# Attention products in the four quarters of TensorE's array, with a PSUM bank for each chunk, in a fused attention and two-layer MoE kernel

## The chip, the cores and the metric

The kernel runs on one core of a Trainium2 chip. The metric is the device time of one execution, in microseconds; 0.2% (about 3.5 us) is what a measurement of this kernel can tell from no change.

## What is computed

Three stages on 4608 tokens (8 batches of 576) of width 512, all fp32. The attention is local: 8 heads of 64 dimensions, and each chunk of 64 tokens attends to itself alone. The products of the change are the two matmuls of the first function.

```python
def _attn_ref(q, k, v):
    q_c = q.reshape(B, H, nc, chunk, D)          # chunk = 64, D = 64
    scores = scale * np.matmul(q_c, k_c.transpose(0, 1, 2, 4, 3))
    scores = scores - np.max(scores, axis=-1, keepdims=True)
    attn = np.exp(scores)
    attn = attn / (np.sum(attn, axis=-1, keepdims=True) + 1e-09)
    return np.matmul(attn, v_c).reshape(B, H, S, D)

def _moe_ref(x, w_gate, w_val, w_out):           # 512 -> 1536 -> 512
    g = x @ w_gate
    silu = g * (1.0 / (1.0 + np.exp(-g)))
    return silu * (x @ w_val) @ w_out
# _moe2_ref: the same with other weights, on x / sqrt(mean(x*x) + 1e-06) * rms_g
```

## The kernel before

**Tiles.** Tokens are worked in tiles of 512: nine of them, one "odd" tile and four pairs. The two layers' large products split each fp32 operand into a high and a low part of type fp32r (x_hi and x_lo, h_hi and h_lo, and so on) and run three passes (high x high, high x low, low x high); a pair of tiles is multiplied by a scheme of seven products in place of eight. A block is one pair with one of 12 slices of the inner width: seven steps i of `up` (L659, six matmuls of 128x128 on 512 columns), each followed by a step of `down` (L690, three matmuls). There are 96 blocks n, 12 for each pair and 48 for each layer. The weights' sums and parts are made on the way ("preps": GpSimd adds, ScalarE takes the high part, VectorE and GpSimd the low one) and kept in DRAM.

**Units.** Attention works in 36 units of 128 tokens, that is two chunks of 64, with all eight heads. For one unit: the scores (L595, tile names att, up_b or dn_a for the bank), row maximum and subtraction on VectorE (`center`, L796 and L798), exponential on ScalarE (L1033), sum, reciprocal and multiplication on VectorE (`divide`, L804 to L811; GpSimd multiplies for the first three units), four transposes on TensorE (L605), a copy to SBUF on ScalarE (`turn`, L1040), the products with the values (L614), and a copy of the outcome to the next stage's input on ScalarE (`keep_x`, L1056; for units 0 to 3 L1046, then the low part on VectorE, L816). Queries and keys of a unit lie with the head's dimensions of both chunks on 128 partitions. To keep the chunks apart, the keys come from DRAM with zeros: for each head a matrix of 128x128 with the two chunks' keys on its diagonal, 512 KB a unit. One matmul then gives both chunks' scores for a head: 128 rows of contraction, 64 rows of output (the even heads in the upper, the odd ones in the lower half of the partitions), 128 columns. `turn` writes the transposed weights into the diagonal blocks of the same buffer (kp), so that the value product is of the same form. Scores, transposes and outcome of a unit use one PSUM bank in turn; consecutive units alternate between two.

**Order.** Each engine runs one list, written out by hand, and engines wait for each other by semaphores. Units 0 to 3 come first, alone. Units 4 to 11 run within the odd tile's stage of layer 0, one in each slice f: up products (L700), scores of one unit, up products, transposes of the unit before, down products (L720), its value product. Units 12 to 35 run in the blocks of the first three pairs, eight in each pair, one a block from its second on. There `unit_steps(n, i, at)` names the unit whose place `at` steps after its start falls on step i of block n: scores at 0, center 1, exponential 3, divide 5, transposes 7, turn 8, value product 10, keep 11. Since a unit starts every 7 steps, the transposes of a unit and the scores of the next one meet in one step; the scores stand first. Even blocks carry the VectorE, ScalarE and GpSimd work on the hidden layer of two blocks (`h_s1` and so on, L863 to L885), odd ones don't. All DMAs are issued on the SP queue; keys, queries and values of a unit are loaded when the buffer's last user is through.

Of the kernel before, what the change touches and what calls it, by code (L numbers as in the profile page):

```python
# [4 lines left out]
P = 128  # L5
# [114 lines left out]
def build(nc, q_in, k_in, v_in, wu_in, wd_in, rms_g_in, out):  # L120
# [7 lines left out]
    with ctx:  # L128
# [53 lines left out]
        kp_bufs = [by_head(a) for a in [kp0[:, :], kp1[:, :], kp2[:, :]] + [e[:, 1024:2048] for e in early]]  # L182
# [19 lines left out]
        def unit_ps(u):  # L202
            if u < UNITS:
                return (att_ps[0], up_ps[1], att_ps[1], dn_ps[0])[u]
            return (att_ps[0], up_ps[1] if u < EARLY else att_ps[1])[u % 2]
# [92 lines left out]
        each = lambda a: a.unsqueeze(2).to_broadcast([P, HEADS, CHUNK])  # L298

# [45 lines left out]
        def _(sp):  # L345
# [105 lines left out]
            def load_qk(u):  # L451
                b, gone = qk_of(u), before(u, qk_of)
                for what in "qk":
                    if gone is not None:
                        sp.wait_ge(transposed if what == "q" else pv_done, gone + 1)
                    if what == "q":
                        sp.dma_start(q_bufs[b], q_in[u, :, :]).then_inc(qk_loaded[b], 16)
                    else:
                        sp.dma_start(kp_bufs[b].rearrange("p h n -> p (h n)"), k_in[u, :, :]).then_inc(qk_loaded[b], 16)
# [123 lines left out]
        def _(pe):  # L583
            pe.wait_ge(consts_ready, 3)

            def scores(u):
                b, ps = qk_of(u), unit_ps(u)
                pe.wait_ge(qk_loaded[b], 32 * QK_NTH[u])
                if u >= UNITS + 2:
                    pe.wait_ge(xraw_done, u - 2 - UNITS + 1)  # L590
                if u == EARLY + 1:
                    pe.wait_ge(odd_staged, KC)
                for h in range(HEADS):
                    rows, cols = slice(CHUNK * (h % 2), CHUNK * (h % 2 + 1)), slice(P * (h // 2), P * (h // 2 + 1))
                    mm = pe.matmul(ps[rows, cols], q_bufs[b][:, CHUNK * h:CHUNK * (h + 1)], kp_bufs[b][:, h, :], start=True, stop=True)  # L595
                mm.then_inc(scores_done, 1)

            def transposes(u):
# [3 lines left out]
                else:  # L602
                    pe.wait_ge(probs_ready, u - POOL_PRODUCTS + 1)
                for m in range(HEAD_PAIRS):
                    mm = pe.transpose(ps[:, m * P:(m + 1) * P], probs[:, m * P:(m + 1) * P], ident[:, :])  # L605
                mm.then_inc(transposed, 1)

            def weighted(u):
                v_sb, probs_t, ps = v_bufs[v_of(u)], kp_bufs[qk_of(u)], unit_ps(u)
                pe.wait_ge(probs_t_ready, u + 1)  # L610
                pe.wait_ge(v_loaded[v_of(u)], 16 * V_NTH[u])
                for h in range(HEADS):
                    rows, cols = slice(CHUNK * (h % 2), CHUNK * (h % 2 + 1)), slice(P * (h // 2), P * (h // 2 + 1))
                    mm = pe.matmul(ps[rows, cols], v_sb[:, CHUNK * h:CHUNK * (h + 1)], probs_t[:, h, :], start=True, stop=True)  # L614
# [139 lines left out]
            for n in range(BLOCKS):  # L754
                for i in range(7):
# [36 lines left out]
        def _(dve):  # L792
            def center(u):
                b, ps = qk_of(u), unit_ps(u)
                dve.wait_ge(scores_done, u + 1)
                dve.tensor_reduce(row_max[:, b, :], by_head(ps[:, :]), AX.X, ALU.max).then_inc(max_done, 1)  # L796
                dve.wait_ge(max_done, u + 1)
                dve.tensor_tensor(by_head(q_bufs[b]), by_head(ps[:, :]), each(row_max[:, b, :]), ALU.subtract).then_inc(centered, 1)  # L798
# [14 lines left out]
            def odd_x_low(u):  # L813
                cols = slice(u * P, (u + 1) * P)
                dve.wait_ge(odd_x_hi, u + 1)
                dve.tensor_tensor(x_lo[:, 5:7, :, cols].rearrange("p j c n -> p (j c) n"),  # L816
                                  unit_ps(u)[:, :].rearrange("p (k n) -> p k n", k=KC),
                                  x_hi[:, 5:7, :, cols].bitcast(fp32).rearrange("p j c n -> p (j c) n"), ALU.subtract).then_inc(odd_x_lo, 1)
# [207 lines left out]
        def _(act):  # L1026
# [8 lines left out]
            def turn(u):  # L1035
                probs_t, ps = kp_bufs[qk_of(u)], unit_ps(u)
                act.wait_ge(transposed, u + 1)
                for c in range(2):
                    rows = slice(CHUNK * c, CHUNK * (c + 1))
# [464 lines left out]
```

## Time and profile before

| what | value |
|---|---|
| median of 3 runs | 1772.09 us |
| lowest and highest | 1771.79, 1773.88 us |
| the profiled execution | 1774.0 us |
| its span, from first to last instruction | 1772.2 us |
| TensorE busy | 1709.0 us, 96% |
| VectorE, ScalarE, GpSimd busy | 70%, 50%, 55% |
| moved by DMA | 464.04 MB, 262 GB/s in the mean |

The rows below are from one profiled execution. In them PE is TensorE, PEld its weight loads, DVE VectorE, ACT ScalarE, POOL GpSimd, SP the queue that issues DMAs. L595 is a line of the kernel before. A matmul of fp32 operands leaves two records, an fp32 transpose one, a matmul of fp32r operands one. The end of a matmul is modelled, and records overlap, so distances between starts are the better measure. PEclk is the granted TensorE clock as a share of 2.4 GHz.

### The profile page before, as it was taken

Reading aid. Unit: us, or ns where it says so; the run is one execution under the profiler, and the core shown is the slowest. Engines: PE = TensorE matmul, PEld = TensorE weight load, DVE = VectorE, ACT = ScalarE, POOL = GpSimd, SP = SyncE. Lnnn points to the kernel's source line nnn. Section 1 sums busy time; section 2 is a strip of 40 time slices with the busy share of each in tenths; the row PEclk is TensorE's granted clock in tenths of the full one; section 3 lists DMA queues with packets and bytes.
Section 4 is the critical chain, followed back from the end, with each engine's and each line's share of the span. In section 5 each row is a group of like instructions: output and inputs, shape, how many; then the busy total and the mean of one; then the engine's idle time right before and its main releaser. Section 6 shows DMA issues by size and latency. Waiting matters only on the chain.

```text
span 1772.2 us, 24330 instructions
## 1 busy us (share of the span) xinstructions
PE 1709.0 (96%) x8227; PEld 1376.9 (78%) x8227; DVE 1244.6 (70%) x1604; ACT 883.6 (50%) x1399; POOL 972.7 (55%) x826
## 2 busy tenths in 40 slices
PE   7898999999999999999999999999999999999999
PEld 6676778778877887777777777787878787888787
DVE  5445677777768767778787787877787777766711
ACT  5664566546665566545445534543444344433311
POOL 3447656754548444776768785755475547523200
PEclk9999999999999999999999999999999999999999
DMA  8999998689977999689887987575557556755662
GB/s 313 372 324 318 324 323 299 219 299 338 312 266 243 331 313 297 215 302 325 275 279 247 354 257 260 205 269 185 191 212 263 185 195 202 247 189 188 228 228 85
DMA packets 265179, 464.04 MB, mean 262 GB/s; under 512 B 14560, under 2 KB 125152, under 8 KB 263904
## 3 DMA queue, kind: packets, MB, share of 16 engines
q1 hardware_dynamic: 265056, 462.48, 76.3%
q8 instruction: 67, 1.10, 0.3%
q14 instruction: 56, 0.46, 0.1%
HBM read 368.05 MB, written 94.37 MB: 261 GB/s over the span
## 4 chain that ended last, share of the span: by engine, by line
PE 55%; DVE 13%; issue 7%; DMA 3%; POOL 1%; SPq 0%; ACT 0%; DVEq 0%
PE up_b L659 14%; PE up_e L659 9%; PE up_a L659 8%; PE dn_b L690 7%; PE dn_e L690 5%; PE dn_a L690 5%; DVE acc L901 3%; DVE h_lo L885 3%; DMA prep_raw<-wu_in 2%; PE up_e L700 2%; DVE h_sum L869 2%; PE up_a L700 2%; DVE xraw L916 1%; PE att L614 1%; PE att L595 1%
## 5 line engine op out<-in xcount | busy, mean ns | idle before, releaser
L659 PE MATMUL up_b<-x_hi,wu 128*128 128x512 f32 x1152 | 407.2, 394 | 3.1 <-DVE h_even L852 1.9
L659 PE MATMUL up_e<-x_hi,wu 128*128 128x512 f32 x768 | 271.1, 394 | 1.4 <-POOL x_lo L1350 1.4
L659 PE MATMUL up_a<-x_hi,wu 128*128 128x512 f32 x768 | 267.7, 389 | 2.4 <-DMA wu<-wu_kept 2.4
L659 PEld LDWEIGHTS up_b<-x_hi,wu 128*128 128x128 f32 x1152 | 216.7, 188 | 57.7 <-DVE h_even L852 4.9
L690 PE MATMUL dn_b<-h_hi,wd 128*128 128x512 f32 x576 | 225.7, 392 | 6.5 <-DVE h_lo L885 6.2
L901 DVE TENSOR_TENSOR acc<-dn_b,acc 128x512 f32<-128x512 f32 x256 | 175.4, 685 | 74.2 <-PE dn_b L690 73.5
L659 PE MATMUL up_b<-x_lo,wu 128*128 128x512 f32 x576 | 225.1, 391 | 0.0
L1374 POOL TENSOR_TENSOR h_lo<-h_even,h_hi 128x512 fp32r<-128x512 f32 x48 | 65.0, 1354 | 264.9 <-ACT h_hi L1147 264.9
L901 DVE TENSOR_TENSOR acc<-dn_e,acc 128x512 f32<-128x512 f32 x176 | 120.4, 684 | 120.9 <-PE dn_e L690 120.8
L1355 POOL TENSOR_TENSOR h_even<-gate,h_even 128x512 f32<-128x512 f32 x96 | 139.4, 1461 | 75.8 <-DVE h_even L857 61.1
L690 PE MATMUL dn_e<-h_hi,wd 128*128 128x512 f32 x384 | 152.5, 397 | 19.2 <-DVE h_lo L885 19.0
L659 PEld LDWEIGHTS up_a<-x_hi,wu 128*128 128x128 f32 x768 | 144.1, 188 | 32.7 <-DMA wu<-wu_kept 2.8
L659 PEld LDWEIGHTS up_e<-x_hi,wu 128*128 128x128 f32 x768 | 144.2, 188 | 32.0 <-issue 2.3
L1130 ACT ACTIVATE gate<-up_b 128x512 f32<-128x512 f32 x96 | 57.3, 597 | 209.7 <-PE up_b L659 209.5
L885 DVE TENSOR_TENSOR h_lo<-h_sum,h_hi 128x512 fp32r<-128x512 f32 x144 | 159.0, 1130 | 1.3 <-POOL h_sum L1368 1.3
L659 PE MATMUL up_e<-x_lo,wu 128*128 128x512 f32 x384 | 149.6, 389 | 0.0
L1147 ACT ACTIVATE h_hi<-h_sum 128x512 fp32r<-128x512 f32 x192 | 120.2, 626 | 58.7 <-DVE h_sum L869 50.6
L690 PE MATMUL dn_a<-h_hi,wd 128*128 128x512 f32 x384 | 149.4, 389 | 0.0
L659 PE MATMUL up_a<-x_lo,wu 128*128 128x512 f32 x384 | 149.4, 389 | 0.0
L690 PEld LDWEIGHTS dn_b<-h_hi,wd 128*128 128x128 f32 x576 | 108.2, 188 | 35.2 <-issue 9.0
L1076 ACT ACTIVATE prep<-prep_raw 128x512 fp32r<-128x512 f32 x108 | 66.5, 625 | 127.0 <-POOL prep_raw L1319 72.7
L659 PEld LDWEIGHTS up_b<-x_lo,wu 128*128 128x128 f32 x576 | 108.4, 188 | 21.3
(192 smaller groups left out, 3673.7 us busy)
## 6 DMA issues: line engine op xcount, KB each, us to landing
wu<-wu_kept SPq DMA_DIRECT2D x96, 1024.0 KB, 6.1
wu<-wu_kept SPq DMA_DIRECT2D x96, 768.0 KB, 7.9
wd<-wd_kept SPq DMA_DIRECT2D x108, 512.0 KB, 5.4
wd<-wd_kept SPq DMA_DIRECT2D x96, 384.0 KB, 6.9
wu_kept<-prep SPq DMA_DIRECT2D x96, 256.0 KB, 2.9
prep_raw<-wu_in SPq DMA_DIRECT2D x72, 256.0 KB, 6.9
kp<-k_in SPq DMA_DIRECT2D x30, 512.0 KB, 6.2
wu_kept<-ow SPq DMA_DIRECT2D x12, 1024.0 KB, 6.3
```

The costliest lines, as they stand in the source:

```text
L595: mm = pe.matmul(ps[rows, cols], q_bufs[b][:, CHUNK * h:CHUNK * (h + 1)], kp_bufs[b][:, h, :], start=True, stop=True)
L659: mm = pe.matmul(up_ps[BANK_OF[i]][:, :], wu[:, slot, c, wp, W_AT[i], :], (x_hi, x_lo)[xp][:, i, c, :], start=OPENS[i] and c == 0 and z == ...
L690: mm = pe.matmul(dn_ps[BANK_OF[j]][:, :], wd[:, slot, wp, W_AT[j], :], (h_hi, h_lo)[hp][:, j, :], start=OPENS[j] and z == 0, stop=z == 2, ...
L700: mm = pe.matmul(to[:, :], ow[:, slot, k % 2, wp, BLOCK_AT[of], :], (x_hi, x_lo)[xp][:, xi, k % 2, :], start=k == 0 and z == 0, stop=k == ...
L869: dve.tensor_tensor(h_sum[:, 1, :], h_buf(2 * g, 0), h_buf(2 * g + 1, 0), ALU.add).then_inc(h_sum_dve, 1)
L885: dve.tensor_tensor(h_lo[:, j, :], of, h_hi[:, j, :].bitcast(fp32), ALU.subtract).then_inc(h_lo_dve, 1)
L901: dve.tensor_tensor(to, dn_ps[of][:, :], to, ALU.add).then_inc(acc_done, 1)
L1076: act.activation(hi, raw, ACT.Copy).then_inc(prep_hi, 1)
L1130: act.activation(gate[:, t, :], up_ps[t][:, :], ACT.Silu).then_inc(silu_done, 1)
L1147: act.activation(h_hi[:, j, :], of, ACT.Copy).then_inc(h_hi_done, 1)
L1355: pool.tensor_tensor(h_buf(n, t), gate[:, t, :], h_buf(n, t), ALU.mult).then_inc(h_pool, 1)
L1374: pool.tensor_tensor(h_lo[:, j, :], of, h_hi[:, j, :].bitcast(fp32), ALU.subtract).then_inc(h_lo_pool, 1)
```

## The change

Keys come without zeros, 256 KB a unit. Each score and value product of a head becomes two, one for each chunk, of 64 rows of contraction, 64 of output and 64 columns: the chunk chooses the upper or lower half of the array's rows (the partitions of both operands), the head the half of its columns. A unit now has two PSUM banks, one for each chunk; the first half of each holds the scores, the second half the transposed weights and then the outcome. The first four units use all eight banks; units 4 to 11 share att_0 and up_b, units 12 to 35 att_0 and att_1. VectorE and ScalarE take each bank by itself: two maxima and two subtractions of half the size, two copies of 256 columns in `turn` (on 128 partitions, where they were 64 partitions by 512), two in `keep_x`. Because two units now meet in the same banks, waits are added: transposes wait for the keep of the unit before (and for the next unit's centring in the odd stage), `turn` and the value product for the next unit's centring. In the blocks the transposes go ahead of the next unit's scores, turn moves from step 8 to 9, the value product from 10 to 11, keep from 11 to 12.

The core of the diff:

```diff
-            return (att_ps[0], up_ps[1] if u < EARLY else att_ps[1])[u % 2]
+                return (att_ps, (up_ps[1], dn_ps[0]), (dn_ps[1], dn_ps[2]), (up_ps[0], up_ps[2]))[u]
+            return (att_ps[0], up_ps[1]) if u < EARLY else att_ps
+        follows = lambda u: u + 1 < ALL_UNITS and (u + 1 < EARLY or (u + 1 - EARLY) % (2 * UNITS) != 0)
...
             def scores(u):
+                if u > UNITS:
+                    pe.wait_ge(centered, u)
...
-                    mm = pe.matmul(ps[rows, cols], q_bufs[b][:, CHUNK * h:CHUNK * (h + 1)], kp_bufs[b][:, h, :], start=True, stop=True)
+                    for c in range(2):
+                        mm = pe.matmul(ps[c][of_chunk(h % 2), cols], q_bufs[b][of_chunk(c), CHUNK * h:CHUNK * (h + 1)],
+                                       kp_bufs[b][of_chunk(c), CHUNK * h:CHUNK * (h + 1)], start=True, stop=True)
...
             def transposes(u):
+                if UNITS <= u < EARLY - 1:
+                    pe.wait_ge(centered, u + 2)
+                if u > UNITS:
+                    pe.wait_ge(xraw_done, u - 1 - UNITS + 1)
...
             def weighted(u):
+                if u >= UNITS and follows(u):
+                    pe.wait_ge(centered, u + 2)
...
+                    for u in unit_steps(n, i, 7):
+                        transposes(u)
                     for u in unit_steps(n, i, 0):
                         scores(u)
-                    for u in unit_steps(n, i, 7):
-                        transposes(u)
-                    for u in unit_steps(n, i, 10):
+                    for u in unit_steps(n, i, 11):
                         weighted(u)
...
-                dve.tensor_reduce(row_max[:, b, :], by_head(ps[:, :]), AX.X, ALU.max).then_inc(max_done, 1)
+                for c in range(2):
+                    dve.tensor_reduce(top(c), unit_scores(u, c), AX.X, ALU.max).then_inc(max_done, 1)
...
             def turn(u):
+                if u >= UNITS and follows(u):
+                    act.wait_ge(centered, u + 2)
+                for part in range(2):
+                    copied = act.activation(probs_t[:, 256 * part:256 * (part + 1)], ps[part][:, 256:512], ACT.Copy)
...
-                    for u in unit_steps(n, i, 8):
+                    for u in unit_steps(n, i, 9):
                         turn(u)
-                    for u in unit_steps(n, i, 11):
+                    for u in unit_steps(n, i, 12):
                         keep_x(u)
```

On TensorE, where the transposes of unit 13 and the scores of unit 14 meet in block 3, the list before has the following (dn_e is a down step, up_e the next up step, qv holds unit 13's weights, kp and q the keys and queries of unit 14):

```order
L690 MATMUL dn_e<-h_lo,wd 128x512
L690 MATMUL dn_e<-h_hi,wd 128x512
L595 MATMUL att<-kp,q 64x128 [waits xraw_done,qk_loaded2]
L595 MATMUL att<-kp,q 64x128 x7
L605 MATMUL att<-ident,qv 128x128 [waits probs_ready]
L605 MATMUL att<-ident,qv 128x128 x3
L659 MATMUL up_e<-x_hi,wu 128x512 [waits val1_done]
```

and the list after has:

```order
L713 MATMUL dn_e<-h_lo,wd 128x512
L713 MATMUL dn_e<-h_hi,wd 128x512
L624 MATMUL att<-ident,qv 128x128 [waits xraw_done,probs_ready]
L624 MATMUL att<-ident,qv 128x128 x3
L608 MATMUL att<-kp,q 64x64 [waits xraw_done,centered,qk_loaded2]
L608 MATMUL att<-kp,q 64x64 x15
L682 MATMUL up_e<-x_hi,wu 128x512 [waits val1_done]
```

The transposes moved ahead of the scores, and 8 matmuls became 16 of half the columns. On ScalarE, in an even block, the list before has (L1040 is turn, the L1117 and L1153 copies serve the up and down banks, L1147 the hidden layer, L1130 is the SiLU, L1033 the next unit's exponential):

```order
L1147 ACTIVATE h_hi<-h_odd 128x512 [waits dn_done,h_dve]
L1040 ACTIVATE kp<-att 64x8x64 [waits transposed]
L1040 ACTIVATE kp<-att 64x8x64
L1117 ACTIVATE h_even<-up_b 128x512 [waits up_done]
L1153 ACTIVATE dn_b<-dn_a 128x512 [waits acc_done,dn_done]
L1147 ACTIVATE h_hi<-h_sum 128x512 [waits dn_done,h_sum_pool]
L1130 ACTIVATE gate<-up_a 128x512 [waits h_pool,up_done]
L1033 ACT_TABLE_LOAD
L1033 ACTIVATE qv<-qv 128x512 [waits centered]
```

and the list after has, with the turn at L1070:

```order
L1180 ACTIVATE h_hi<-h_odd 128x512 [waits dn_done,h_dve]
L1150 ACTIVATE h_even<-up_b 128x512 [waits up_done]
L1186 ACTIVATE dn_b<-dn_a 128x512 [waits acc_done,dn_done]
L1180 ACTIVATE h_hi<-h_sum 128x512 [waits dn_done,h_sum_pool]
L1070 ACTIVATE kp<-att 128x256 [waits centered,transposed]
L1070 ACTIVATE kp<-att 128x256
L1163 ACTIVATE gate<-up_a 128x512 [waits h_pool,up_done]
L1062 ACT_TABLE_LOAD
L1062 ACTIVATE qv<-qv 128x512 [waits centered]
```

The turn moved behind three copies, directly ahead of the SiLU, and waits for VectorE's centring too.

## Rows read from the trace of the kernel before

**Rows 1.** Page, busy time by engine: us, share of the span, instructions.
```profile
PE 1709.0 (96%) x8227; PEld 1376.9 (78%) x8227; DVE 1244.6 (70%) x1604; ACT 883.6 (50%) x1399; POOL 972.7 (55%) x826
```

**Rows 2.** Table by stretch: us, busy time of each engine, PEclk, DMA share, GB/s.
```profile
0.00:27.20 27.20, 16.81 (x145) 13.18 (x145) 13.85 (x26) 13.90 (x21) 5.23 (x12) 0.87 0.97 353
...
52.00:104.00 52.00, 47.05 (x287) 36.54 (x284) 25.14 (x41) 33.47 (x45) 22.95 (x33) 0.95 1.03 370
104.00:158.00 54.00, 47.81 (x261) 38.15 (x262) 25.83 (x33) 30.29 (x40) 32.63 (x37) 0.96 0.87 310
158.00:200.00 42.00, 38.23 (x179) 30.29 (x179) 25.34 (x22) 21.77 (x31) 31.11 (x25) 0.93 0.99 350
```

**Rows 3.** TensorE in order of time, around one unit: start, length, instructions merged.
```profile
213.82 0.39 PE L690 MATMUL dn_e<-h_hi,wd 128*128 128x512 f32 x1
214.14 1.09 PE L595 MATMUL att<-kp,q 128*64 128x128 f32 x16
215.16 0.66 PE L605 MATMUL att<-ident,qv 128*128 128x128 f32 x4
215.58 0.48 PE L659 MATMUL up_e<-x_hi,wu 128*128 128x512 f32 x1
...
221.93 1.09 PE L614 MATMUL att<-kp,qv 128*64 128x128 f32 x16
```

**Rows 4.** The same, what of the scores had started by 214.25 us.
```profile
214.14 0.33 PE L595 MATMUL att<-kp,q 128*64 128x128 f32 x2
```

**Rows 5.** Score and value products by form: shortest/median/longest ns, first and last start.
```profile
L595 PE MATMUL att<-kp,q x96: 272/273/323, 214.1 to 666.2; 128*64 128x128 f32 x96
...
L614 PE MATMUL att<-kp,qv x432: 272/273/421, 16.3 to 724.8; 128*64 128x128 f32 x144
```

**Rows 6.** TensorE in order of time, the second unit's scores at the start.
```profile
7.74 1.98 PE L595 MATMUL up_b<-kp,qv 128*64 128x128 f32 x16 [0.87 <-DMA kp<-k_in]
```

**Rows 7.** VectorE's subtraction and multiplication for unit 13; TensorE's transposes of unit 19.
```profile
204.67 0.69 DVE L798 TENSOR_TENSOR qv<-att,row_max 128x512 f32<-128x512 f32 x1
...
213.79 0.69 DVE L811 TENSOR_TENSOR qv<-qv,row_scale 128x512 f32<-128x512 f32 x1
...
317.65 0.66 PE L605 MATMUL att<-ident,qv 128*128 128x128 f32 x4 [0.33 <-DVE qv L811]
```

**Rows 8.** ScalarE in order of time, even block 2.
```profile
202.29 1.18 ACT L1040 ACTIVATE kp<-att 64x512 f32<-64x512 f32 x2
...
204.51 0.62 ACT L1147 ACTIVATE h_hi<-h_sum 128x512 fp32r<-128x512 f32 x1
205.03 0.59 ACT L1130 ACTIVATE gate<-up_a 128x512 f32<-128x512 f32 x1
...
209.03 0.57 ACT L1056 ACTIVATE xraw<-att 128x512 f32<-128x512 f32 x1
```

**Rows 9.** DMA issues, keys (units in kp): KB each, median us to landing.
```profile
kp<-k_in SPq DMA_DIRECT2D x30, 512.0 KB, 6.2
```

**Rows 10.** Waits: total us, times, longest; last, TensorE in order of time.
```profile
PE dn_e L690 <- DVE h_lo L885: 19.0, 20, 2.9
PE att L595 <- ACT xraw L1056: 8.5, 3, 3.5
PE up_a L700 <- POOL ow L1298: 5.9, 1, 5.9
...
POOL prep_raw L1313 <- DMA prep_raw<-wu_in: 35.3, 8, 7.9
...
196.06 0.50 PE L659 MATMUL up_a<-x_hi,wu 128*128 128x512 f32 x1 [2.36 <-DMA wu<-wu_kept]
```

**Rows 11.** Small VectorE and large ScalarE instruction, start of the span.
```profile
14.12 0.17 DVE L806 TENSOR_SCALAR row_sum<-row_sum 128x8 f32<-128x8 f32 x1
...
15.88 1.04 ACT L1062 ACTIVATE ow<-ow_raw 128x1024 fp32r<-128x1024 f32 x1
```

More of the change, by code:

```diff
@@ L181, in build @@
         v_bufs = [qv0[:, 512:1024], qv1[:, 512:1024], None] + [e[:, 512:1024] for e in early]
-        kp_bufs = [by_head(a) for a in [kp0[:, :], kp1[:, :], kp2[:, :]] + [e[:, 1024:2048] for e in early]]
+        kp_bufs = [kp0[:, 0:512], kp1[:, 0:512], kp2[:, 0:512]] + [e[:, 1024:1536] for e in early]
         xt = {1: halves(qv0[:, :]), 2: halves(qv1[:, :]), 5: halves(kp2[:, :])}
@@ L793, in center @@
             def center(u):
[L794 removed]
+                b = qk_of(u)
+                to = q_bufs[b].rearrange("p (m c n) -> p m c n", m=HEAD_PAIRS, c=2)
+                top = lambda c: row_max[:, b, HEAD_PAIRS * c:HEAD_PAIRS * (c + 1)]
                 dve.wait_ge(scores_done, u + 1)
[L796 to L798 removed]
+                for c in range(2):
+                    dve.tensor_reduce(top(c), unit_scores(u, c), AX.X, ALU.max).then_inc(max_done, 1)
+                dve.wait_ge(max_done, 2 * u + 1)
+                dve.tensor_tensor(to[:, :, 0, :], unit_scores(u, 0), each_pair(top(0)), ALU.subtract)
+                dve.wait_ge(max_done, 2 * u + 2)
+                dve.tensor_tensor(to[:, :, 1, :], unit_scores(u, 1), each_pair(top(1)), ALU.subtract).then_inc(centered, 1)
             def divide(u):
@@ L813, in odd_x_low @@
             def odd_x_low(u):
-                cols = slice(u * P, (u + 1) * P)
                 dve.wait_ge(odd_x_hi, u + 1)
-                dve.tensor_tensor(x_lo[:, 5:7, :, cols].rearrange("p j c n -> p (j c) n"),
-                                  unit_ps(u)[:, :].rearrange("p (k n) -> p k n", k=KC),
-                                  x_hi[:, 5:7, :, cols].bitcast(fp32).rearrange("p j c n -> p (j c) n"), ALU.subtract).then_inc(odd_x_lo, 1)
+                for c in range(2):
+                    cols = slice(u * P + c * CHUNK, u * P + (c + 1) * CHUNK)
+                    low = dve.tensor_tensor(x_lo[:, 5:7, :, cols].rearrange("p j c n -> p (j c) n"), unit_outcome(u, c),
+                                            x_hi[:, 5:7, :, cols].bitcast(fp32).rearrange("p j c n -> p (j c) n"), ALU.subtract)
+                low.then_inc(odd_x_lo, 1)
             def split_up_lo(f):
@@ L1055, in keep_x @@
                     act.wait_ge(x_lo_pool, 3 * pair)
-                act.activation(xraw[:, half, :, col * P:(col + 1) * P], unit_ps(u)[:, :].rearrange("p (k n) -> p k n", k=KC), ACT.Copy)\
-                   .then_inc(xraw_done, 1)
+                for c in range(2):
+                    cols = slice(col * P + c * CHUNK, col * P + (c + 1) * CHUNK)
+                    kept = act.activation(xraw[:, half, :, cols], unit_outcome(u, c), ACT.Copy)
+                kept.then_inc(xraw_done, 1)
             def split_up_hi(f):
@@ L1465, in chunks @@
         return np.ascontiguousarray(a.transpose(axes)).reshape(ALL_UNITS, P, 512)
-    def on_diagonal(a):
-        wide = np.zeros((ALL_UNITS, 2, CHUNK, HEADS, 2, CHUNK), a.dtype)
-        of = a.reshape(ALL_UNITS, 2, CHUNK, HEADS, CHUNK)
-        for c in range(2):
-            wide[:, c, :, :, c, :] = of[:, c]
-        return wide.reshape(ALL_UNITS, P, HEADS * P)
     def up_blocks(w_gate, w_val):
@@ L1487 @@
         "q_in": chunks(q, (0, 1, 5, 2, 3, 4)),
[L1488 removed]
+        "k_in": chunks(k, (0, 1, 5, 2, 3, 4)),
         "v_in": chunks(v, (0, 1, 4, 2, 3, 5)),
```

32 lines of the change are left out of this document (18 added, 14 removed).

## The prediction

> **What bounds the kernel now.** I read the page's busy shares first. TensorE is busy for 96% of the span, VectorE for 70% [rows 1]: time off TensorE's stream is time off the kernel, unless something else is late instead. Then the table by stage, for where this doesn't hold. The first 27.2 us (four units of attention alone) and the stretch up to about 200 us have the DMA engines at 0.87 to 1.03 of their time and TensorE idle in places; from 735 us on there is no attention left (the last value product starts by 724.8 [rows 5]). So the change can act in three places: the start, the stage of the odd tile up to 158 us, and the blocks from 158 to 735 us, in which 24 of the 36 units lie and TensorE is nearly always busy.
>
> Then TensorE's rows around one unit. A score product starts at 214.14 and the transposes behind it at 215.16; a value product at 221.93 has the same length [rows 3]. That is 1.02 us each, two for each unit. One product is 8 matmuls of 128 contraction rows, 64 output rows and 128 columns, in 16 records of the profile (two for each fp32 matmul). How they lie inside matters here. A transpose of 128 columns has one record, and its four start 0.11 us apart once they run: from 215.16 to the up product at 215.58 there are 0.42 us, of which the first takes 0.17 [rows 3]; that is 109 ns for 128 columns, alone on the array. 16 records at 109 ns would be 1.74 us. They take (1.09 - 0.27) / 15 = 54.5 ns each, from the length of the group and the 0.27 us of one record [rows 3, 5]. The first two of a group, seen alone, cover 0.33 us together, and the longest record of that group is 0.323 us: they start within 0.01 us of each other [rows 4, 5]. So the two column halves of the array already work side by side, each on a head of its own. In the first products, at the lower granted clock, the same 16 take 1.98 us [rows 6], twice as long: what limits them follows the array's clock, and is not the issue of instructions at its present rate.
>
> **The change part by part.** *The products.* Each matmul becomes two of 64x64x64, one for each chunk, on the upper and the lower half of the array's rows: 16 matmuls and 32 records in place of 16, each over 64 columns, so about 54.5 ns where it now is 109. Three prices. If all four quarters work side by side: 32 / 4 x 54.5 = 0.44 us a product, 0.43 less than the 16 x 54.5 = 0.87 of now. If only two do: 0.87, nothing gained. If they run one after the other: 1.74, a loss of 0.87. The entry and exit of a product (0.1 us on either side) is paid now too. I take the first: it is what the two halves do now, with the other split of the same array, operands from other partitions and another bank for the output. In the blocks that is 24 x 2 x 0.43 = 20.6 us.
>
> A rule speaks against it. In the Trainium skill, "TensorEngine Tiling (Array Packing)", section "Instruction Overhead", warns not to take the split out of a dimension that is already small, and "TensorE: Matmul & The Clock Gate", section "Back-to-back issue gap", gives some 60 cycles, about 25 ns, as the least distance of two matmuls of up to 64 columns. By that rule an estimate is 32 x 25 = 0.80 us a product, 0.07 less than now and 3.4 us in the blocks in place of 20.6. The pair that starts within 0.01 us [rows 4] doesn't agree with it, for records on different parts of the array.
>
> *Keys.* A unit's keys are 512 KB, half of them zeros [rows 9]; now 256 KB. In the first 158 us twelve units are loaded, 3.1 MB less, which at 353 to 370 GB/s [rows 2] is 8.7 us of transfers. Half of this lies before the first odd-tile product at 27.2 us: score products there wait for keys (0.87 us at 7.74 [rows 6]), and behind them stands a chain through VectorE and ScalarE, so I count 3 of 4.4 us. In the odd tile's stage TensorE stands still four times, 8.5 us in three waits for the copy of a unit's result, which stands behind a weight piece on ScalarE, and 5.9 for a weight's low part behind such a piece on GpSimd [rows 10]; those pieces wait for their loads, with the DMA engines full [rows 2, 10]. I count 4 of 4.3 us. TensorE's own gain of 16 x 0.43 = 6.9 us there goes into the same stalls, and counts nothing as long as the transfers end last; were it to count in full, it would be 7 more. Between 172 and 183 us three more units load 0.8 MB less ahead of the weight that TensorE awaits for 2.36 us until 196.06 [rows 10]: at 350 GB/s [rows 2] up to 2.2 us, I count 1.5.
>
> *Transposes ahead of the next scores.* In a block, unit u's transposes stood behind the scores of u+1 and now stand ahead of them, 1.02 us earlier. They wait for VectorE's multiplication. For unit 13 it runs from 213.79 to 214.48, and the scores started at 214.14 [rows 3, 7]: 0.34 us too late, and 0.05 from its end to a transpose, as at 317.65 [rows 7]. So 0.39 us of new idle time. It is the same, 0.34 to 0.35, for units 13, 15, 17 of each group of eight, nine in all; the eighth unit of a group already waits so (317.65), and for the even units the multiplication ends 1.0 us or more ahead. VectorE gets there in its own order from TensorE's up product of the step before, and no attention product lies between, so nothing of it shifts: 9 x 0.39 = 3.5 us. At worst the longer maximum below adds to each: 9 x 0.73 = 6.6.
>
> *One bank for each chunk.* Reading a bank in halves makes two instructions of one. VectorE's maximum and subtraction: 0.69 us at 512 elements [rows 7] and 0.17 at 8 [rows 11] put 256 at 0.43, so 4 x 0.43 = 1.72 in place of 1.38, 0.34 more a unit. ScalarE's turn becomes 2 x 0.37 in place of 1.18 us (0.59 at 512, 1.04 at 1024 [rows 8, 11]); keeping the result becomes 0.74 in place of 0.58. Cover: VectorE idles over a quarter of the span [rows 1], ScalarE half. I count zero; all of VectorE's part uncovered would be 24 x 0.34 = 8 us.
>
> *New waits on banks.* Since a unit's scores and its neighbour's outcome now share banks, ScalarE's turn waits until VectorE has centred the next unit. In odd blocks that is early. In even blocks VectorE's subtraction ends at 205.36 [rows 7], with the longer form 205.7, and the turn (moved one step later, behind the ScalarE copy of 204.51 [rows 8]) ends near 206.5. Queued behind it on ScalarE are the SiLU that ran at 205.03, the exponential, two splits and the copy of 209.03 [rows 8]; the value product behind one more up and down step would come at 204.73 - 0.43 + 2.05 = 206.35, plus the 0.43 and more that the unit's transposes may lose. So it meets its wait within a few tenths: I count zero, and 12 even blocks x 0.5 = 6 us at worst. The SP queue's load of keys for u+3 waits for a product one step later, about 2 us; behind it stands the weight load for the end of that block, which waits longer anyway.
>
> **The sum**, against the profiled execution's 1774.0 us: -3 - 4 - 1.5 - 20.6 + 3.5 = -25.6, 1748.4. That execution lies 1.9 us over the median of the three, so 1746.5.
>
> **Rivals.** *Two quarters at a time* (one row half after the other, or a least distance of 27 ns between records): the products cost what they do, the loads still gain and the new stalls still cost: -3 - 4 - 1.5 + 3.5 = -5, so 1767. For it: no row shows two row halves together. Against it: the two column halves [rows 4]. By the least distance in the skill's page it would be 1764. Chance 0.17.
> *Slower: records one after the other.* If a row half waits for the other, and the passes of one fp32 matmul follow each other, a product is 1.74 us: 48 x 0.87 = 42 us more in the blocks, in all 1774 + 42 - 5 - 2 = 1809. It decides from a product of about 0.97 us on, where 48 x 0.10 eats the 5 us that the loads leave. For it: 64 records need issuing, weights included, twice as many as now, and no row shows a rate above one in 27 ns kept up through a product. Against: the doubled time at the lower clock [rows 6] shows that issue isn't the limit yet. Chance 0.13.
> *Faster products, but the blocks wait for VectorE.* The waits that TensorE already has on VectorE's low parts (19.0 us [rows 10]) grow, and the turn in even blocks is late: 1746.5 + 8 + 6 = 1760. Chance 0.14 (within the forecast's sign).
> *The transfers bound less than I think*, TensorE's 6.9 us count too, and the low clock after each long stall goes: 1738. Chance 0.1.
>
> **How the numbers follow.** Forecast 1746.5, chance 0.46, its own range 1741 to 1754. The range for 8 in 10 takes in the last two rivals and the two-quarter case up to 1767: 1736 to 1767. A measurement tells about 0.2%, 3.5 us, from no change. Faster: 0.46 + 0.14 + 0.1 and half of the two-quarter case, 0.78; same 0.08; slower 0.14.
>
> **What would show it.** In the profile after: a score product from its first record to the next instruction at about 0.6 us in place of 1.02; if 1.0, the two-quarter rival; if 1.9, the slow one. Transposes of units 13, 15, 17 idle some 0.4 us behind VectorE's multiplication. The stalls before 158 us and the one at 196 shorter, the first odd-tile product near 24 us. ScalarE idle before the turn in even blocks. Wrong it would be if the product doesn't shrink, or if TensorE's stalls in the blocks grow by more than some 6 us.

## The result, and the profile after

The changed kernel takes 1758.03 us (median; 1754.57 to 1761.09), the kernel before 1772.44 beside it: a ratio of 0.9916, with an interval of 0.9903 to 0.9930. The forecast was 1746.5. So the sign and the main mechanism hold, and 14.4 us came where 25.6 were expected (the profiled executions, 1772.2 and 1757.6 us of span, differ by 14.6). The time lies outside the 1741 to 1754 of the forecast itself and within the 1736 to 1767 that took in the rivals.

TensorE's busy time, on the page of after; it fell by 22.1 us, with a seventh more instructions [rows 1]:

```profile
PE 1686.9 (96%) x9379; PEld 1359.2 (77%) x9379; DVE 1252.5 (71%) x1680; ACT 868.1 (49%) x1435; POOL 979.0 (56%) x826
```

The table by stretch of after, with the columns and stretches of [rows 2]:

```profile
52.00:104.00 52.00, 46.17 (x422) 35.91 (x422) 28.28 (x55) 33.12 (x51) 25.80 (x35) 0.93 1.01 356
104.00:158.00 54.00, 45.14 (x310) 35.67 (x309) 25.84 (x33) 26.22 (x41) 32.87 (x38) 0.94 0.85 299
```

From 52 to 158 us TensorE is busy 3.6 us less than before, in the same time: what the products saved there became idle time, and some of it went to a lower granted clock (0.93 and 0.94, where it was 0.95 and 0.96). The DMA engines are about as full as they were.

TensorE in order of time, after, at one unit of an even block (start, length, merged instructions). [rows 3] has the same groups in an odd block of before, with the scores ahead of the transposes:

```profile
195.03 0.40 PE L682 MATMUL up_a<-x_hi,wu 128*128 128x512 f32 x1
195.26 0.60 PE L624 MATMUL att<-ident,qv 128*128 128x128 f32 x4
195.79 0.69 PE L608 MATMUL att<-kp,qv 64*64 64x64 f32 x32
196.42 0.50 PE L682 MATMUL up_e<-x_hi,wu 128*128 128x512 f32 x1
```

The score product is 0.63 us up to the next instruction, where it was 1.02, with twice the records. How they lie shows where a product stands that writes two tiles by name, in the odd tile's stage (after, TensorE in order of time):

```profile
36.32 0.27 PE L608 MATMUL att<-kp,qv 64*64 64x64 f32 x1
36.32 0.27 PE L608 MATMUL up_b<-kp,qv 64*64 64x64 f32 x1
36.33 0.27 PE L608 MATMUL att<-kp,qv 64*64 64x64 f32 x1
36.34 0.27 PE L608 MATMUL up_b<-kp,qv 64*64 64x64 f32 x1
36.42 0.22 PE L608 MATMUL att<-kp,qv 64*64 64x64 f32 x1
...
36.48 0.22 PE L608 MATMUL att<-kp,qv 64*64 64x64 f32 x1
```

Four records start within 0.02 us of each other, by the order of the program one for each quarter; the next four come 0.06 us later once they run (36.42, 36.48). So four quarters work side by side.

The other side of the account is an odd block (after, TensorE in order of time; then VectorE's multiplication there):

```profile
408.85 0.39 PE L713 MATMUL dn_e<-h_hi,wd 128*128 128x512 f32 x1
409.57 0.65 PE L624 MATMUL att<-ident,qv 128*128 128x128 f32 x4 [0.33 <-DVE qv L839]
410.16 0.69 PE L608 MATMUL att<-kp,q 64*64 64x64 f32 x32
410.78 0.50 PE L682 MATMUL up_e<-x_hi,wu 128*128 128x512 f32 x1
```

```profile
408.82 0.69 DVE L839 TENSOR_TENSOR qv<-qv,row_scale 128x512 f32<-128x512 f32 x1
```

The transposes follow the down product by 0.72 us here; in the even block they follow the up product by 0.23. So 0.49 us are lost behind the multiplication, which ends at 409.51. The waits of after, by engine and releaser (total us, times, longest), against [rows 10]:

```profile
PE dn_e L713 <- DVE h_lo L914: 18.6, 20, 2.9
PE att L608 <- ACT xraw L1089: 9.7, 3, 3.9
PE up_a L723 <- POOL ow L1331: 6.9, 1, 6.9
...
PE att L624 <- DVE qv L839: 3.6, 9, 0.6
```

The first three were 19.0, 8.5 and 5.9. The stalls of the odd tile's stage (the second and third line) did not shrink, they grew.

To follow a gain through the kernel, compare the start of the same block in both traces. After is ahead by 2.9 us at the first odd-tile product, 0.5 at the second slice of that stage, 2.3 at block 2, 13.2 at block 36, behind the last unit, and 14.6 at the end. So the blocks from block 2 on gave 10.9 us, all that lies before them 2.3, and the last 1.4 came behind block 36.

### The profile page after: what moved, and what is told of

It is laid out like the page before. It is cut to its first block, busy times and chain, and to the rows that moved or that the text cites. A ratio compares the mean times of both kernels' runs of the same rounds, so it can differ in the third digit from the quotient of the medians.

```text
span 1757.6 us, 26808 instructions
## 1 busy us (share of the span) xinstructions
PE 1686.9 (96%) x9379; PEld 1359.2 (77%) x9379; DVE 1252.5 (71%) x1680; ACT 868.1 (49%) x1435; POOL 979.0 (56%) x826
## 4 chain that ended last, share of the span: by engine, by line
PE 54%; DVE 15%; issue 7%; DMA 2%; POOL 1%; SPq 0%; ACT 0%; DVEq 0%
PE up_b L682 13%; PE up_e L682 9%; PE up_a L682 8%; PE dn_b L713 7%; PE dn_e L713 5%; PE dn_a L713 5%; DVE acc L930 4%; DVE h_lo L914 4%; PE up_e L723 2%; DVE h_sum L898 2%; PE up_a L723 2%; DMA prep_raw<-wu_in 1%; DVE xraw L945 1%; DVE x_lo L871 1%; DVE kp L939 1%
## 5 line engine op out<-in xcount | busy, mean ns | idle before, releaser
L682 PE MATMUL up_e<-x_hi,wu 128*128 128x512 f32 x768 | 275.4, 399 | 2.0 <-POOL x_lo L1383 2.0
L713 PE MATMUL dn_e<-h_hi,wd 128*128 128x512 f32 x384 | 152.2, 396 | 18.9 <-DVE h_lo L914 18.6
```

The costliest lines, as they stand in the source:

```text
L682: mm = pe.matmul(up_ps[BANK_OF[i]][:, :], wu[:, slot, c, wp, W_AT[i], :], (x_hi, x_lo)[xp][:, i, c, :], start=OPENS[i] and c == 0 and z == ...
L713: mm = pe.matmul(dn_ps[BANK_OF[j]][:, :], wd[:, slot, wp, W_AT[j], :], (h_hi, h_lo)[hp][:, j, :], start=OPENS[j] and z == 0, stop=z == 2, ...
```

## The experiments

All ran on the chip beside the kernel before, whose median was 1771.5 to 1773.9 us. "Against after" is the difference of the ratios times 1772 us; with these intervals it is good to some 3.6 us.

| run | median us | ratio, interval | against after |
|---|---|---|---|
| after | 1758.03 | 0.9916, 0.9903 to 0.9930 | 0 |
| e1, wide keys | 1759.5 | 0.9924, 0.9909 to 0.9939 | +1.4 |
| e2, multiplication a step earlier | 1750.0 | 0.9866, 0.9850 to 0.9883 | -8.9 |
| e3, chunk outside head | 1772.11 | 0.9990, 0.9981 to 1.0000 | +13.1 |
| e4, keep ahead of the weight pieces | 1751.27 | 0.9878, 0.9863 to 0.9893 | -6.7 |
| e5, products of the odd stage twice | 1758.0 | 0.9918, 0.9903 to 0.9933 | +0.4 |
| e6, extra products at the start | 1756.51 | 0.9913, 0.9899 to 0.9926 | -0.5 |
| e7, e2 and e4 together | 1745.02 | 0.9848, 0.9835 to 0.9862 | -12.0 |
| e9, order back | 1750.35 | 0.9884, 0.9868 to 0.9899 | -5.7 |
| e11, e9 and e4 together | 1747.91 | 0.9862, 0.9848 to 0.9875 | -9.6 |
| e8, the kernel before with both edits of e7 | 1777.06 | 1.0026, 1.0016 to 1.0036 | |
| e12, the kernel before with the edit of e4 | 1770.34 | 0.9990, 0.9980 to 0.9999 | |

**e3: which quarters stand next to each other in the stream.**

```diff
-for h in range(HEADS):
-    for c in range(2):
+for c in range(2):
+    for h in range(HEADS):
         mm = pe.matmul(...)   # scores; the value product likewise
```

> The changed kernel with the loops over chunk and head exchanged in both products: the eight matmuls of one row half first, then the eight of the other, so that neighbours alternate between two quarters, not four. Same matmuls, same count. Theory: the gain is four quarters side by side, and matmuls start in program order; then a product goes from 0.63 us to about 1.07, and 48 of them in the blocks cost 48 x 0.43 = 20.6 us: 1778, above the kernel before. Rival: the gain comes from the shorter matmuls alone, or the queue finds the free row half by itself: 1758.

The same 16 matmuls on the same operands; neighbours now change only the column half, since the chunk (the row half) changes once, in the middle. TensorE in order of time, in the odd block shown above:

```profile
412.56 0.97 PE L608 MATMUL att<-kp,q 64*64 64x64 f32 x32
413.46 0.50 PE L682 MATMUL up_e<-x_hi,wu 128*128 128x512 f32 x1
```

0.90 us to the next instruction instead of 0.62 (1.07 was expected), and the kernel is back at the time of before (1778 was expected). So the gain is not in the size or the number of the matmuls, but in the order in which they are issued: four quarters in turn against two. One thing changes along with it: eight neighbours now write one bank, where they alternated between two. These runs don't separate the two, though the pairs of [rows 4] start together in one bank. This is the price of the two-quarter rival, measured: 0.12 us a product under before's 1.02, which the moved transposes (below) eat up.

**e2 and e9: the transposes ahead of the next scores.** e2 gives VectorE's multiplication an earlier step, e9 undoes the move of the transposes.

```diff
-for u in unit_steps(n, i, 5):     # e2, VectorE
+for u in unit_steps(n, i, 4):
     divide(u)
```

> The changed kernel with one edit: in the blocks VectorE's divide (sum, reciprocal, multiplication) of a unit stands at step 4 in place of step 5, ahead of the second value sum and of a hidden-layer low part. Theory: the transposes that moved ahead of the scores wait for this multiplication, 0.5 to 0.8 us in each of the 12 even-block units; done earlier, those waits go, and 12 x 0.5 = 6 us with them: 1752. Rival: VectorE is what these blocks wait for anyway, and the time comes back at the up and down steps that wait for the value sum and the low part: 1757 to 1759.

```diff
+for u in unit_steps(n, i, 0):     # e9, TensorE
+    scores(u)
 for u in unit_steps(n, i, 7):
     transposes(u)
-for u in unit_steps(n, i, 0):
-    scores(u)
```

> The changed kernel with one part undone: in the blocks a unit's transposes stand behind the next unit's scores again. Theory: the stalls of 0.49 to 0.72 us behind VectorE's multiplication, twelve or so, go, and little else moves: 1758.0 - 7 = 1751 us, with the odd-unit blocks gaining about 0.7 us each over the kernel before, like the even ones. Rival: the order itself has a price on the array (the transposes run straight on from the down products without a change of the array's split, the group being 0.37 us shorter in the new order than in the old, 0.43 forecast), or the wait reappears in front of the scores on ScalarE's keep: 1755 to 1760.

Both gave about what the theory asked for. TensorE in order of time in the same odd block, first e2:

```profile
403.68 0.39 PE L713 MATMUL dn_e<-h_hi,wd 128*128 128x512 f32 x1
403.91 0.60 PE L624 MATMUL att<-ident,qv 128*128 128x128 f32 x4
```

and e9:

```profile
401.53 0.39 PE L713 MATMUL dn_e<-h_hi,wd 128*128 128x512 f32 x1
401.85 0.69 PE L608 MATMUL att<-kp,q 64*64 64x64 f32 x32
402.47 0.66 PE L624 MATMUL att<-ident,qv 128*128 128x128 f32 x4
```

In e2 the transposes start 0.23 us behind the down product, with no wait; in e9 the scores cover it. From block 2 to block 36 e2 gains 17.3 us on the kernel before and e9 17.5, where after gains 10.9. But 1.6 of e9's 17.5 are not the move's. They lie in block 12, which has no attention: behind a wait of 2.9 us for a low part, which all traces have there, the granted clock is low in after and high in e9. Tables by stretch, after, then e9, each over the 4 us that start about 1 us behind that wait:

```profile
368.00:372.00 4.00, 4.00 (x12) 3.14 (x11) 1.97 (x3) 0.76 (x2) 3.46 (x2) 0.57 0.95 362
```

```profile
362.30:366.30 4.00, 4.00 (x19) 3.30 (x18) 2.65 (x5) 0.76 (x2) 3.51 (x2) 1.00 0.86 328
```

Block 12 takes 19.09 and 17.54 us. Of the other traces e11 is like e9, and all the rest, that of before too, are like after; why is not shown. Without it the move costs 5.0 us by e9, and 6.3 by e2, which also takes away waits of the eighth units that the kernel before had too.

Two sizes make up most of it. Block 15, from its first up product to that of block 16, takes 17.17 us before, 16.97 after and 16.38 in e9; block 16 takes 17.17, 16.45 and 16.38. So in five of the odd blocks (15, 17, 19, 27, 29) the move costs 0.59 us, and in even blocks, where nothing waits, 0.07. The rival of e9, that the move has a price or a gain on the array of its own, is right only in those 0.07. A new wait did come up in e9, though not the one that its rival had named, in the first group of eight units, where TensorE now reaches a down product too early:

```profile
243.47 0.47 PE L713 MATMUL dn_b<-h_hi,wd 128*128 128x512 f32 x1 [0.32 <-DVE h_lo L914]
```

**e1: the loads alone.** The keys are loaded with their zeros again, 512 KB a unit, which nothing reads.

```diff
-sp.dma_start(kp_bufs[b], k_in[u, :, :])
+sp.dma_start(kp_wide[b], k_in[u, :, :])   # the host array with zeros behind each row
```

> The changed kernel, but each unit's key load moves 512 KB again: the 256 KB of keys and as many zeros behind them, which nothing reads. Everything else is as changed, so the difference to the changed kernel (1758.0 us) is what the smaller loads are worth. The forecast put 8.5 us on them (3 at the start, 4 in the odd tile's stage, 1.5 before block 2): then 1766. The theory now, from the trace after: the start's gain of 2.9 us is partly theirs and the odd stage got nothing: 1759 to 1762. Rival: the loads are hidden throughout and the start's gain is all the products': 1758.

1.4 us slower than after, within what can be told apart. The odd tile's first product stands at 24.63 us, 2.6 us ahead of before, though the loads are as large as there. The one place where the loads show is block 2, where TensorE awaits a weight; e1's row, then after's:

```profile
194.78 0.50 PE L683 MATMUL up_a<-x_hi,wu 128*128 128x512 f32 x1 [4.04 <-DMA wu<-wu_kept]
```

```profile
193.77 0.50 PE L682 MATMUL up_a<-x_hi,wu 128*128 128x512 f32 x1 [0.81 <-DMA wu<-wu_kept]
```

**e5 and e4: what bounds the odd tile's stage.** e5 runs each score and value product of units 4 to 11 twice, e4 puts ScalarE's copy of a unit's result ahead of the weight pieces.

```diff
-for h in range(HEADS):                # e5, scores and weighted
+for h in [*range(HEADS)] * (2 if UNITS <= u < EARLY else 1):
```

> The changed kernel with every score and value product of units 4 to 11 (those of the odd tile's stage, 32 to 158 us) run twice into the same place: 16 more products of 0.63 us, 10 us more work for TensorE in a stage in which it stands still for about 20 us. Theory: TensorE's products don't bound this stage, so what the change saved on them there (about 6 us) could not come out at the end: at most 3 us more, 1758 to 1761. Rival: they do bound it in most slices, and the saving was lost to something else: 1766 to 1768.

```diff
+if 1 <= f <= 2 * UNITS:               # e4, ScalarE
+    keep_x(UNITS + f - 1)
 for k in ODD_PREP_AT[f]:
     split_prep_hi(k)
-if 1 <= f <= 2 * UNITS:
-    keep_x(UNITS + f - 1)
```

> The changed kernel with one edit: in the odd tile's stage ScalarE copies a unit's outcome ahead of the weight pieces of that slice, not behind them. In the trace after, TensorE waits 3.9, 3.9 and 2.0 us for this copy, which stands behind pieces whose loads land late. Theory A: the order makes those waits, the transfers themselves leave room; they go, 8 to 10 us: about 1749. Theory B: the stage is bound by its transfers, and the waits come back at the next weights (the wait of 7 us at 155.7 grows): 1756 to 1758.

A product run twice takes 1.09 us up to the next instruction instead of 0.62, so TensorE has 16 x 0.47 = 7.5 us more to do, not 10, and it cost 0.4 us. The three stalls behind the copy shrank (waits of e5; 9.7 in after):

```profile
PE att L608 <- ACT xraw L1089: 7.0, 3, 3.2
```

In the traces, from the second slice to the eleventh, e5 takes 1.4 us longer than after, stands idle 3.9 us less, and has a granted clock of 0.97 where after has 0.95. So little of what the change takes off TensorE in this stage can come out. The reason stands in after's rows of one stall; GpSimd, ScalarE and TensorE, each in order of time:

```profile
45.20 0.46 POOL L1346 TENSOR_TENSOR prep_raw<-prep_raw 128x128 f32<-128x128 f32 x1 [5.53 <-DMA prep_raw<-wu_in]
```

```profile
47.30 0.63 ACT L1109 ACTIVATE prep<-prep_raw 128x512 fp32r<-128x512 f32 x1 [5.22 <-POOL prep_raw L1352]
49.31 0.63 ACT L1109 ACTIVATE prep<-prep_raw 128x512 fp32r<-128x512 f32 x1 [1.38 <-POOL prep_raw L1352]
49.84 0.36 ACT L1089 ACTIVATE xraw<-att 128x256 f32<-128x256 f32 x1
```

```profile
50.63 0.24 PE L608 MATMUL att<-kp,qv 64*64 64x64 f32 x1 [3.88 <-ACT xraw L1089]
```

A product that is 0.4 us shorter lets TensorE wait 0.4 us longer for a copy (L1089) that stands behind two weight pieces, which wait for a load. With the copy ahead (e4) the stalls behind it are gone from the waits. Waits for keys and for `turn` stand in their place, none of them over 2.4 us in this stage, and the idle time hardly fell. Tables by stretch from the second slice to the eleventh, after, then e4:

```profile
33.51:140.50 106.99, 95.29 (x837) 74.61 (x836) 57.22 (x100) 65.02 (x100) 52.65 (x68) 0.95 0.95 332
```

```profile
29.47:132.83 103.36, 92.32 (x837) 72.26 (x836) 59.68 (x101) 65.17 (x100) 55.46 (x70) 0.98 0.96 344
```

TensorE is idle for 11.7 and 11.0 us (stretch less busy time). What got shorter is its busy time for the same work, 95.3 to 92.3 us, and the granted clock is 0.98 where it was 0.95: in after the clock is low for a while behind stalls of 3.9 us (50.63), 3.9 (76.83) and 1.9 (101.13), in e4 only behind one of 1.9 us (101.80). So 3.0 of these 3.6 us came by way of the clock.

The lead of e4 over the kernel before is 9.6 us at the last slice of the stage (1.9 in after) and 11.6 at block 2 (2.3). Of the 7.7 us between the two at the last slice only those 3.6 can be the edit's: 4.0 stand there at the second slice already, before the edit acts, with after's low clock at the start (below) among them. The same stretch gets shorter by 3.6 to 4.5 us wherever the edit is added (e2 to e7, e9 to e11, before to e12); in the medians the four comparisons give 6.7, 3.2, 3.9 and 1.8 us, by the ratios.

**e6: the clock at the start.** In after's trace the odd tile's first products lie twice as far apart as before, 0.42 to 0.43 us (0.23 before). TensorE in order of time:

```profile
24.34 0.79 PE L723 MATMUL up_a<-x_hi,ow 128*128 128x512 f32 x1 [1.57 <-DVE x_lo L845]
24.94 0.63 PE L723 MATMUL up_a<-x_lo,ow 128*128 128x512 f32 x1
25.36 1.05 PE L723 MATMUL up_a<-x_hi,ow 128*128 128x512 f32 x2
```

They stay so until 30.4 us, which takes back 2.4 of the 2.9 us of lead. In e1, where a record of the clock exists there, the granted clock is 0.50 (1.2 of 2.4 GHz); table by stretch of e1:

```profile
25.00:27.00 2.00, 2.00 (x6) 1.59 (x5) 0.00 (x0) 1.03 (x1) 2.00 (x2) 0.50 1.05 399
```

e6 fills the wait ahead of 24.34 with four products that nothing reads.

```diff
+pe.wait_ge(odd_x_lo, 1)
+pe.wait_ge(wu_lo_dve, 1)
+for _ in range(4):
+    pe.matmul(att_ps[0][:, :], ow[...], ow[...], start=True, stop=True)   # 128x128x512
 pe.wait_ge(odd_x_lo, UNITS)
```

> The changed kernel with four extra products of 128x128x512 (about 1 us at the high clock), whose result nothing reads, ahead of the odd tile's first up product, in a stretch in which TensorE waits anyway for that product's operands. In the profile of the changed kernel the odd tile's first 13 up products or so start 0.43 us apart where the kernel before has 0.23: the engine is at its lower clock until 30.4 us. Theory: more products ahead bring the clock up sooner, but a lead of 2 to 3 us at 33 us is lost again at the next stall in the odd stage, as it was with the loads: 1756 to 1758 us. Rival: the lead stays to the end: 1755.

The up products behind them lie 0.24 us apart from the second on, which is the high clock (e6, TensorE in order of time):

```profile
22.10 1.36 PE L756 MATMUL att<-ow 128*128 128x512 f32 x4
23.74 0.50 PE L723 MATMUL up_a<-x_hi,ow 128*128 128x512 f32 x1 [0.28 <-DVE x_lo L849]
24.07 0.39 PE L723 MATMUL up_a<-x_lo,ow 128*128 128x512 f32 x1
24.31 0.63 PE L723 MATMUL up_a<-x_hi,ow 128*128 128x512 f32 x2
```

The lead at the second slice is 3.8 us instead of 0.5, and the median moves by 1.5 (0.5 by the ratios), which can't be told from nothing. It isn't shown that the extra products did it either: e2 and e9, whose program up to there is that of after, have their first odd-tile products (at 23.61 and 23.29 us) 0.23 to 0.24 us apart without them, and leads of 4.0 and 4.3 us at that slice; e11, with the same program up to there, has the low clock (0.50) from 24 to 27 us. It falls out differently from execution to execution.

**e7, e11, e8, e12: the parts together, and the same edits without the change.**

> The changed kernel with both repairs at once: in the blocks VectorE's multiplication of the weights one step earlier, in the odd tile's stage ScalarE's copy of a unit's result ahead of the weight pieces. If the two lose time in different stages (my theory), their gains add: 1758.0 - 8.0 - 6.8 = 1743 us, with the odd stage as in the one run and blocks 2 to 34 gaining 17 us as in the other. Rival: the same time was won back twice (what the odd stage gives is lost again at the wait for the weights of blocks 1 and 2): 1748 to 1750.

> The changed kernel with its transposes behind the next unit's scores again, and with ScalarE's copy of a unit's result ahead of the weight pieces in the odd tile's stage. Theory: the order won 7.7 us alone and the copy 6.8, in different stages, so both give 1758.0 - 14.5 = 1743.5 us, as much as the same copy with VectorE's multiplication one step earlier (1745.0). Rival: the two remedies differ, because transposes straight behind the down products save a switch of the array: then 1745 for the other and 1747 or more here.

> The kernel before, with the same two edits and nothing of the change. Theory: the multiplication's step is worth little there, since only the eighth unit of a group waits for it (about 0.35 us each, 1 us in all), while the copy ahead of the weight pieces removes part of the 8.5 us of stalls that were there before the change too: 1772.4 - 1 - 5 = 1766 us. The change on top of equal edits is then worth 1743 - 1766 = -23 us, near what was forecast for it. Rival: the copy pays only because the change took transfers out of the odd stage: 1771 to 1773, no change.

> The kernel before, with ScalarE's copy of a unit's result ahead of the weight pieces in the odd tile's stage, and nothing else. In the run with both edits the odd tile's stage ended 4.2 us earlier, some 3 of these were lost again up to block 4 at the weights of blocks 2 and 3, and the blocks with attention then lost 6 us. Theory: that loss comes from the multiplication's step alone (it stands ahead of the low parts that the down products wait for), so here it is absent and 1 to 2 us of the gain stay: 1771 us, no change. Rival: the copy costs in the blocks itself: 1775 or more.

The two remedies of e7 act in different stages, and in the traces they add: 10.5 us of lead at block 2, and 17.1 more up to block 36. In the medians 13.0 of the 14.8 us that were expected came (1745.0). With the order back in place of the earlier multiplication (e11) it is 1747.9, and the intervals of the two overlap; which of them is better stays open. e7 is the fastest version here, 1.5% under the kernel before.

e8 missed: not 1766, but 1777. Its lead is 4.2 us at block 0; 3.3 of it are lost by block 4 (0.9 in a longer wait for the weight of block 2), and then it falls behind by 5.1 us up to block 36. The waits of e8 show on what (19.0 in 20 of them before, [rows 10]):

```profile
PE dn_e L690 <- DVE h_lo L885: 23.3, 29, 2.9
```

The earlier multiplication pushes back VectorE's low parts, which the down products wait for. In the changed kernel the same edit did not do this (18.6 in e7). e12, without that edit, is at 1770.3, as expected, with no loss in the blocks. Its lead of 5.6 us from block 2 on in the profiled execution is more than the 1.2 us of its medians, so its size is uncertain. On equal ScalarE order the change is then worth 1770.3 - 1751.3 = 19.0 us in place of 14.4, by the medians. That the copy is worth more with the change than without (6.7 against 1.2 to 1.8 us) is not shown: it was worth 3.2 and 3.9 us beside e2 and e9, and in the traces the odd stage gains as much by it without the change (4.5 us from the second slice to the eleventh, with a granted clock of 1.00 in place of 0.95).

## Why the prediction was right or wrong, point by point

*The products.* Right. 0.63 us against "about 0.6"; by the length of the blocks with the order back, 17.17 - 16.38 = 0.79 us a unit, where 0.86 was forecast. That would be 19.0 of the 20.6 us for 24 units; e9 gained 15.9 from block 2 to 36 (without block 12), 6.3 in each of the two later groups and 3.3 in the first, where the new wait took some back. The two-quarter rival and the slow one fell; e3 shows that the first would have come true with the loops the other way round. That the first products ran at the lower clock had been read from their length alone. No record of the clock reaches back to 7.74 us, but a value product at 20.37 us in before takes 1.91 us where the granted clock is 0.50, which bears the reading out. An estimate by the rule of the Trainium skill weighed there ("TensorE: Matmul & The Clock Gate", section "Back-to-back issue gap") was 0.80 us a product. The trace does not agree with it for records that go to different quarters, whose starts lie about 0.01 us apart.

*Transposes ahead of the next scores.* The mechanism was right, the term mis-sized: 5.0 us by the trace of e9 and 6.3 by that of e2, where 3.5 were forecast and 6.6 given as the worst case, for another cause. The forecast counted the idle time from where the scores had started, 0.32 us behind the down product [rows 3], but transposes of the same shape as the down products can start 0.23 behind: 0.49 instead of 0.39. It left out that the eighth units wait longer too, and the 0.07 us of the even blocks. And it took all groups for alike: in the first, 0.72 us were lost at 246.20, and in block 31 hardly anything.

*Loads.* The step that failed: -3 at the start, -4 in the odd stage, -1.5 ahead of block 2, 8.5 us for smaller transfers. e1 gives the whole of them as 1.4 us, give or take 3.6. The first came as a number (24.34 us, forecast "near 24"), but by luck: e1 has 2.6 of the 2.9 us with the large loads. Seven executions with the program of after up to there start the odd tile between 23.0 and 24.3 us, three with that of before (e8 and e12 too) between 25.9 and 27.2, so some 1 us of it may be the loads'. The third came in this trace (a stall of 0.81 us instead of 2.36, and 4.04 in e1), though the same stall is 2.88 us in e5, whose loads are small too. And a lead at 24 us is worth little while the stage behind it is held by something else, as this stage was: by the weight pieces that wait for their loads, and by the copy that stands behind them in ScalarE's queue. The forecast had named that copy and its place, and then concluded from full DMA engines that fewer bytes would shorten the wait: it grew from 8.5 to 9.7 us. Putting the copy first did remove it (e4), but other waits came in its place, and what was won came mostly through the clock. That TensorE's own 6.9 us would vanish there was right (e5).

How far one trace can be read here, e2 and e9 tell, whose first 158 us are the program of after: their leads at block 2 are 5.2 and 7.0 us, where after has 2.3. So a part of the missing 6 us belongs to the execution that was profiled, with its low clock at 24 to 30 us (2.4 us of lead, above); how large a part in the medians stays open.

*Halves on VectorE and ScalarE.* Counted as zero, and better than the estimate. VectorE's four halves start 0.33 us apart (after, VectorE in order of time):

```profile
30.80 0.42 DVE L822 TENSOR_REDUCE row_max<-att 128x4 f32<-128x256 f32 x1 [6.51 <-PE up_b L608]
31.14 0.41 DVE L822 TENSOR_REDUCE row_max<-up_b 128x4 f32<-128x256 f32 x1
31.47 0.41 DVE L824 TENSOR_TENSOR early_sets<-att,row_max 128x256 f32<-128x256 f32 x1
31.80 0.41 DVE L826 TENSOR_TENSOR early_sets<-up_b,row_max 128x256 f32<-128x256 f32 x1
```

That is 1.41 us for all four, where 1.72 was feared. In the median of the 36 units the four take 1.41 us from the first start to the last end, and so did the two of before.

*New waits on banks.* Zero was nearly right: in the blocks the value product waited for `turn` once, in even block 2, and `turn` waited for VectorE's subtraction (after, TensorE, then ScalarE):

```profile
204.70 0.69 PE L636 MATMUL att<-kp,qv 64*64 64x64 f32 x32 [0.50 <-ACT kp L1070]
```

```profile
203.99 0.66 ACT L1070 ACTIVATE kp<-att 128x256 f32<-128x256 f32 x2 [1.76 <-DVE qv L826]
```

*The sum.* Forecast -8.5 - 20.6 + 3.5 = -25.6; the traces give -2.3 ahead of block 2, -15.9 for the products and +5.0 for the move (both by e9, without block 12), and -1.4 behind block 36, not traced further: -14.6. The time came out next to the rival of blocks that wait for VectorE (1760), by luck and not by its way: the waits on the low parts did not grow (18.6 us), and `turn` was late only there.

## What to carry to other kernels

Small products in the quarters of the array paid here by the order in which they were issued: put matmuls for all four quarters next to each other, and measure one group up to the next instruction. An engine's saving is worth what the wait that ends last in that stage lets through; ask first what stands ahead of the releasing instruction in its own queue. When an edit removes a wait, compare idle time, busy time and granted clock of the same stretch before saying what it won. Where an instruction is moved ahead of others, count its wait from the earliest moment it could start in the new place, not from where its neighbour started in the old one.

## What the runs showed of the hardware that was not expected

- The same 32 records of a 64x64x64 product group take 0.63 us when four quarters alternate and 0.90 when two do (e3), so the rate is set by who stands next to whom (or by the bank that neighbours write, which changes along).
- Halving a VectorE instruction from 512 to 256 columns cost nothing here: 0.41 us each, started 0.33 apart, four in the 1.41 us that two had taken.
- TensorE's clock behind the first four units was high from the first odd-tile product on in some executions (e2 at 23.61 us, e9 at 23.29) and low until 30.4 us (after) or about 27 (e11) in others, with the same program up to there.
- In the odd tile's stage the same work took TensorE 95.3 us with stalls of up to 3.9 us (after) and 92.3 with stalls of up to 2.4 (e4), at nearly the same idle time: granted clock 0.95 and 0.98.
